# First tile of the experts: last four row blocks by one-hot products, and first-layer products with high weights first

## What was changed

The first tile is loaded after the scatters of the first eight blocks. The rows of the other four blocks are added to it on TensorE: for each block a 0/1 matrix `hot` (slot number equal to the token's place) is formed, on GpSimd for blocks 8 and 9 and on VectorE for 10 and 11, and the block's rows are multiplied by it into the same PSUM banks into which the loaded rows were turned. GpSimd's scatters of blocks 8 to 11 wait for the tile's load. The products that kept TensorE's clock up there go away. ScalarE rounds the first weights of expert 0 between its work for the last blocks; VectorE writes the tile's low part before the low parts of the weights. In every expert's first layer all 64 products with high weights come before the 32 with low weights, and only these wait for the low weights.

```diff
@@ constants
+C_SLOT = C_ID2 + P + HD
+    small[:, C_SLOT:C_SLOT + TILE] = np.arange(TILE)[None, :] + 1
+HOT = 4
@@ SyncE
             for q in range(4):
                 load_w1(0, q)
+            sp.dma_start(slots[:, :], small[:, C_SLOT:C_N]).then_inc(slots_in, 16)
...
-            for s in range(XRING):
-                sp.wait_ge(scattered[s], 16 * NB // XRING)
+            for j in range(NB - HOT):
+                sp.wait_ge(scattered[j], 16)
             sp.dma_start(xr[:, :, :], rows(xs, 0, TW).rearrange("(a p) n -> p a n", p=P)).then_inc(first_tile_in, 16)
+            for j in range(NB - HOT, NB):
+                sp.wait_ge(scattered[j], 16)
             sp.wait_ge(pads_ready, 1)
@@ GpSimd
             for g, (a, z) in enumerate(GROUPS):
+                if a == NB - HOT:
+                    pool.wait_ge(slots_in, 16)
+                    pool.wait_ge(places_read, g + 1)
+                    for j in range(a, z):
+                        pool.tensor_scalar(hot[:, j - a, :], slots[:, :], places[:, j, 0:1], None,
+                                           ALU.is_equal).then_inc(hot_early, 1)
+                    pool.wait_ge(first_tile_in, 16)
                 pool.wait_ge(pos_ready, g + 1)
...
-            pool.wait_ge(first_tile_in, 16)
+            for j in range(NB):
+                pool.wait_ge(scattered[j], 16)
@@ ScalarE
             for i in range(1, NB):
...
+                if i == NB - 2:
+                    hi(0, 0, w1h, 0)
                 if i % C < C - 1:
                     decay_state(i)
+            hi(0, 1, w1h, 0)
+            hi(0, 2, w1h, 0)
             kept(len(GROUPS) - 2)
             token_rows(NB - 1)
             kept(len(GROUPS) - 1)
...
-            for q in range(4):
-                hi(0, q, w1h, 0)
+            hi(0, 3, w1h, 0)
...
+            tile_hi(0, 0)
             act.wait_ge(route_ready, 1)
-            tile_hi(0)
@@ VectorE
+            def hot_rows(j, place):
+                dve.tensor_scalar(hot[:, j - (NB - HOT), :], slots[:, :], place, None, ALU.is_equal).then_inc(hot_late, 1)
...
                 dve.wait_ge(places_done, g + 1)
+                if z == NB:
+                    hot_rows(a, at[:, 0, 0:1])
                 dve.tensor_scalar(posi[:, a:z], at[:, :, 0], -1.0, None, ALU.add).then_inc(pos_ready, 1)
...
             count_places(last)
+            dve.wait_ge(slots_in, 16)
+            dve.wait_ge(places_read, last)
+            hot_rows(NB - 2, places[:, NB - 2, 0:1])
             read_places(last)
...
+            tile_lo(0, 0)
             for q in range(4):
                 lo(0, q, w1h, w1l, 0)
-            tile_lo(0)
@@ TensorE
+            def first_turned(dc):
+                return bank[:, dc // 2, dc % 2 * TW:(dc % 2 + 1) * TW]
+
+            def turn_first_rows():
+                pe.wait_ge(first_tile_in, 16)
+                for dc in range(DC):
+                    for th in range(TH):
+                        pe.matmul(first_turned(dc)[:, th * P:(th + 1) * P], xr[:, th, dc * P:(dc + 1) * P], ident,
+                                  start=(dc % 2 == 0 and th == 0), stop=False, is_transpose=True, skip_group_check=True)
+
+            def add_hot(j, dcs):
+                k = j - (NB - HOT)
+                pe.wait_ge(xrow_ready, j + 1)
+                if k < 2:
+                    pe.wait_ge(hot_early, k + 1)
+                else:
+                    pe.wait_ge(hot_late, k - 1)
+                for dc in dcs:
+                    last = pe.matmul(first_turned(dc)[:, 0:TILE], xrow[:, j, dc * P:(dc + 1) * P], hot[:, k, :],
+                                     start=False, stop=(j == NB - 1), skip_group_check=True)
+                    if j == NB - 1 and dc % 2:
+                        last.then_inc(tileT_done, 1)
+
             turn_fresh(last_g - 1)
             turn_places(last_g - 2)
             rows_and_gates(NB - 1)
-            keep_clock(2)
+            turn_first_rows()
+            add_hot(NB - 4, (0, 1))
             turn_fresh(last_g)
             turn_places(last_g - 1)
-            keep_clock(2)
+            add_hot(NB - 4, (2, 3))
+            add_hot(NB - 3, (0, 1))
             turn_places(last_g)
...
-            keep_clock(BUSY)
-            pe.wait_ge(first_tile_in, 16)
-            turn_tile()
+            add_hot(NB - 3, (2, 3))
+            add_hot(NB - 2, range(DC))
+            add_hot(NB - 1, range(DC))
...
-                    pe.wait_ge(w_lo, 8 * e + 4)
+                    pe.wait_ge(w_hi, 8 * e + 4)
                     pe.wait_ge(xl_ready, 2 * g + 2)
                     for fb in range(FB):
...
                         for dc in range(DC):
-                            pe.matmul(to, w1h[:, dc, at], xh[:, dc, 0:TILE], start=(dc == 0), stop=False)
-                            pe.matmul(to, w1h[:, dc, at], xl[:, dc, 0:TILE], start=False, stop=False)
-                            last = pe.matmul(to, w1l[:, dc, at], xh[:, dc, 0:TILE], start=False, stop=(dc == DC - 1))
+                            pe.matmul(to, w1h[:, dc, at], xh[:, dc, 0:TILE], start=(dc == 0 and fb % 2 == 0), stop=False,
+                                      skip_group_check=True)
+                            pe.matmul(to, w1h[:, dc, at], xl[:, dc, 0:TILE], start=False, stop=False, skip_group_check=True)
+                    pe.wait_ge(w_lo, 8 * e + 4)
+                    for fb in range(FB):
+                        to, at = hidden(fb)
+                        for dc in range(DC):
+                            last = pe.matmul(to, w1l[:, dc, at], xh[:, dc, 0:TILE], start=False, stop=(dc == DC - 1),
+                                             skip_group_check=True)
```

More of the change, by code:

```diff
@@ L39 @@
 WARM = 6
-BUSY = 16
 BETWEEN = 2
@@ L63 @@
 C_ID2 = C_HALVES + TH * MAXH
-C_N = C_ID2 + P + HD
+C_SLOT = C_ID2 + P + HD
+C_N = C_SLOT + TILE
 L_CAUSAL, L_KD, L_CG = 0, P, P + H
@@ L131, in sem @@
             return ctx.enter_context(nc.semaphore(name))
-        cst = sb("cst", [P, C_N])
+        cst = sb("cst", [P, C_SLOT])
         ident = cst[:, C_ID:C_ID + P]
@@ L183, in build_kernel @@
         zero = sb("zero", [P, 2 * D])
+        slots = sb("slots", [P, TILE])
+        hot = sb("hot", [P, HOT, TILE])
         table_warm = sb("table_warm", [E, 1])
@@ L232, in build_kernel @@
         lead_in, ydec_in, small_in, gate_in = sem("lead_in"), sem("ydec_in"), sem("small_in"), sem("gate_in")
+        slots_in, hot_early, hot_late = sem("slots_in"), sem("hot_early"), sem("hot_late")
         turned_in = [sem(f"turned_in{s}") for s in range(RING)]
@@ L426, in _ @@
             sp.dma_start(ydec[:, :], decay[:, L_N:]).then_inc(ydec_in, 16)
-            sp.dma_start(cst[:, :], small).then_inc(small_in, 16)
+            sp.dma_start(cst[:, :], small[:, 0:C_SLOT]).then_inc(small_in, 16)
             by_pair = wgate.rearrange("(m a p) e -> p a m e", p=P, a=2)
@@ L629, in _, with hi @@
             decay_state(0)
+            def hi(e, q, into, second):
+                act.wait_ge(raw_in[q], 32 * e + 16 * second + 16)
+                dst = into[:, 2 * q:2 * q + 2, :].rearrange("p a n -> p (a n)") if second else into[:, q, :]
+                act.activation(dst, raw[:, q, :], ACT.Copy).then_inc(w_hi, 1)
             for i in range(1, NB):
@@ L640, in _, with tile_hi @@
             kept(len(GROUPS) - 1)
[L643 to L646, removed]
-            for q in range(4):
-                hi(0, q, w1h, 0)
-            def tile_hi(g):
+            hi(0, 3, w1h, 0)
+            def tile_hi(g, turned=4):
                 for j in range(2):
                     act.wait_ge(tileT_done, 2 * g + j + 1)
-                    act.activation(xh[:, 2 * j:2 * j + 2, :].rearrange("p a n -> p (a n)"), bank[:, 4 + j, :],
+                    act.activation(xh[:, 2 * j:2 * j + 2, :].rearrange("p a n -> p (a n)"), bank[:, turned + j, :],
                                    ACT.Copy).then_inc(xh_ready, 1)
@@ L968, in lo, with tile_lo @@
                 dve.tensor_tensor(part(low), raw[:, q, :], part(high).bitcast(F32), ALU.subtract).then_inc(w_lo, 1)
-            def tile_lo(g):
+            def tile_lo(g, turned=4):
                 for j in range(2):
@@ L973, in tile_lo @@
                     dve.wait_ge(xh_ready, 2 * g + j + 1)
-                    dve.tensor_tensor(part(xl), bank[:, 4 + j, :], part(xh).bitcast(F32), ALU.subtract).then_inc(xl_ready, 1)
+                    dve.tensor_tensor(part(xl), bank[:, turned + j, :], part(xh).bitcast(F32), ALU.subtract).then_inc(xl_ready, 1)
             dve.tensor_copy(seq_row[:, 0:1], bank[0:1, 6, 2 * E - 1:2 * E]).then_inc(seq_step, 1)
+            tile_lo(0, 0)
             for q in range(4):
                 lo(0, q, w1h, w1l, 0)
-            tile_lo(0)
             def prob_link(ins, n):
@@ L1281, in keep_clock @@
                 for _ in range(n):
-                    pe.matmul(bank[:, 0, 0:2 * P], ident, cst[:, 0:2 * P], start=True, stop=True)
+                    pe.matmul(bank[:, 2, 0:2 * P], ident, cst[:, 0:2 * P], start=True, stop=True)
```

(17 more changed lines are left out.)

## The program it belongs to

```python
def _attn_ref(q, k, v):            # stage 1: linear attention with decay, 8 heads
    for t in range(S):
        state = gamma * state + k[:, :, t] (x) v[:, :, t]
        y[:, :, t] = scale * q[:, :, t] @ state

def _moe_ref(x, w_gate, w_local, w1, w2):      # stage 2
    logits = x @ w_gate                        # E = 8
    local_gate = sigmoid(x @ w_local)
    for b in range(B):
        prev_e = -1
        for s in range(S):
            fresh_e = argmax(logits[b, s])
            e = fresh_e if s == 0 or local_gate[b, s] < 0.5 else prev_e
            prev_e = e
            h = maximum(x[b, s] @ w1[e], 0.0)          # 512 -> 1024
            out[b, s] = softmax(logits[b, s])[e] * (h @ w2[e])   # 1024 -> 512

def _moe2_ref(...):                # stage 3: four attention experts, top 2 mixed
```

## Baseline

| what | value |
|---|---|
| time, median of 3 | 431.49 us (429.73 to 431.5) |
| profiled execution: time, span | 432.68 us, 431.1 us |
| granted TensorE clock, mean of the span | 0.992 |
| busy, share of the span: PE / PEld | 95% / 84% |
| busy: DVE / ACT / POOL | 58% / 53% / 18% |
| chain that ended last: PE / DVE / DMA / issue / ACT | 77% / 6% / 6% / 4% / 2% |
| DMA, mean over the span | 181 GB/s, 78.15 MB |

### Its profile

One profiled execution on the slowest core, in us unless ns is written; L12 is line 12 of the kernel. 1 busy time (PEld: TensorE's weight loads), 2 busy tenths in 40 slices (PEclk: granted clock), 3 DMA queues, 4 the chain that ended last, 5 costly groups with the idle time before them and its releaser, 6 DMA issues.

```text
span 431.1 us, 9669 instructions
## 1 busy us (share of the span) xinstructions
PE 408.7 (95%) x3284; PEld 362.5 (84%) x3285; DVE 250.6 (58%) x492; ACT 228.8 (53%) x505; POOL 77.9 (18%) x99
## 2 busy tenths in 40 slices
PE   6998987999999999999999999799999899999986
PEld 5887775797989899999989898699887789988875
DVE  1676778668564747464646464436877441686740
ACT  4866674146645546464636363234766363476643
POOL 1011113101010101010000002610397300035330
PEclk9999999899999999999999999989999999999999
DMA  8968698699776767776757932622200030220003
GB/s 273 365 196 277 229 382 304 234 300 318 232 278 220 278 236 269 243 258 257 247 201 255 332 132 56 208 76 74 75 2 1 3 123 24 73 73 0 0 0 146
DMA packets 32522, 78.15 MB, mean 181 GB/s; under 512 B 3881, under 2 KB 4009, under 8 KB 32497
## 3 DMA queue, kind: packets, MB, share of 16 engines
q1 hardware_dynamic: 25953, 59.40, 40.5%
q0 software_dynamic: 4080, 14.16, 9.9%
q10 hardware_dynamic: 2464, 4.27, 2.7%
HBM read 56.29 MB, written 18.38 MB: 173 GB/s over the span
## 4 chain that ended last, share of the span: by engine, by line
PE 77%; DVE 6%; DMA 6%; issue 4%; ACT 2%; SPq 2%; another core or an unknown queue 1%; POOL 1%; DVEq 0%; ACTq 0%; POOLq 0%
PE bank L1343 6%; PE bank L1345 6%; PE bank L1344 6%; PE bank L1330 6%; PE bank L1329 6%; PE bank L1328 6%; PE bank L1455 5%; PE bank L1438 4%; PE bank L1418 3%; DMA raw<-in_w 3%; PE bank L1391 3%; PE bank L1390 3%; PE bank L1392 3%; PE bank L1422 2%; PE bank L1189 2%
## 5 line engine op out<-in xcount | busy, mean ns | idle before, releaser
L1328 PE MATMUL bank<-xh,w1h 128*128 128x240 f32 x256 | 70.2, 274 | 0.5 <-DVE xl L974 0.5
L1330 PE MATMUL bank<-xh,w1l 128*128 128x240 f32 x256 | 70.1, 274 | 0.0
L1329 PE MATMUL bank<-xl,w1h 128*128 128x240 f32 x256 | 70.1, 274 | 0.0
L968 DVE TENSOR_TENSOR w2l<-raw,w2h 128x1024 fp32r<-128x1024 f32 x32 | 37.2, 1220 | 43.4 <-ACT w2h L646 40.8
L646 ACT ACTIVATE w2h<-raw 128x1024 fp32r<-128x1024 f32 x32 | 31.6, 1050 | 51.0 <-PE bank L1345 45.1
L1343 PE MATMUL bank<-w2h,hh 128*128 128x512 f32 x128 | 50.7, 396 | 0.5 <-DVE hl L1027 0.5
L1345 PE MATMUL bank<-w2h,hl 128*128 128x512 f32 x128 | 49.9, 390 | 0.0
L1344 PE MATMUL bank<-w2l,hh 128*128 128x512 f32 x128 | 49.8, 389 | 0.0
L561 POOL TENSOR_SCALAR att<-att,stat,mixw 128x128 f32<-128x128 f32 (+5 forms) x48 | 34.2, 720 | 85.8 <-DVE stat L1136 85.8
L1328 PEld LDWEIGHTS bank<-xh,w1h 128*128 128x128 f32 x256 | 48.6, 190 | 1.2 <-DVE xl L974 0.9
L1329 PEld LDWEIGHTS bank<-xl,w1h 128*128 128x128 f32 x256 | 48.6, 190 | 0.3
(11 more groups left out here) (172 smaller groups left out, 881.4 us busy)
## 6 DMA issues: line engine op xcount, KB each, us to landing
raw<-in_w SPq DMA_DIRECT2D x64, 512.0 KB, 5.4
xr<-tokens_by_expert POOLq DMA_DIRECT2D x8, 512.0 KB, 4.0
tokens_by_expert<-zero POOLq DMA_DIRECT2D x7, 512.0 KB, 5.6
outputs_by_expert<-zero SPq DMA_DIRECT2D x7, 480.0 KB
kt_in<-in_kT SPq DMA_DIRECT2D x12, 256.0 KB
q_in<-in_qT SPq DMA_DIRECT2D x12, 256.0 KB
out<-osb SPq DMA_DIRECT2D x12, 256.0 KB, 2.0
v_in<-in_vR SPq DMA_DIRECT2D x11, 256.0 KB, 3.9
```

Source lines behind the costliest of these rows:

```text
L968: dve.tensor_tensor(part(low), raw[:, q, :], part(high).bitcast(F32), ALU.subtract).then_inc(w_lo, 1)
L1328: pe.matmul(to, w1h[:, dc, at], xh[:, dc, 0:TILE], start=(dc == 0), stop=False)
L1329: pe.matmul(to, w1h[:, dc, at], xl[:, dc, 0:TILE], start=False, stop=False)
L1330: last = pe.matmul(to, w1l[:, dc, at], xh[:, dc, 0:TILE], start=False, stop=(dc == DC - 1))
```

## Forecast, written ahead of the run

The second weights' load was taken to release the second layer; its landing 0 to 2.3 us later through the late reload, passed on unchanged by the TensorE-bound later experts, led to a forecast of 432.6 us, range 428.8 to 436.0.

## Measured

Run time went up by 2.5%.

| | before | after |
|---|---|---|
| median | 430.06 us (10 runs, 428.44 to 431.55) | 441.04 us (10 runs, 438.04 to 442.25) |
| ratio, 95% interval | | 1.0246 [1.022, 1.0272] |
| span of the profiled execution | 431.1 us | 440.7 us |
| granted TensorE clock, mean | 0.992 | 0.977 |

What follows compares the result with a forecast made beforehand.

Steps and rivals of the forecast that it cites:

- a term of 0 to 2.3 us lost: Second weights' last load: out near 90 instead of 84.3, landing at 96 to 98 against 95.7 us.
- same: The outcome that the kernel's time stays the same, given chance 0.42, against faster 0.24 and slower 0.34.
- what bounds the stretch: Before the second layer at 98.64 us two strands end together: TensorE's first layer and the second weights' load.
- a late reload would carry the last choice, the last scatter, the pads and the splits with it: Before the last choice, TensorE handles the reloaded rows; that step moves from 71.94 to about 75.5 us, later steps with it.
- an earlier first layer pays little by itself: Expert 0: an earlier first layer pays only as far as the second weights come earlier; 2 us if on time.
- the load of the second weights releases the second layer: Second layer at 98.64 us: released by weights whose last load goes out at 84.31 and takes 11.38 us.
- the scatter of block 7 lands 4.9 us after its issue: Ahead of the tile's early reload: the eighth scatter, issued at 62.38 us, lands near 67.3.
- the queueing on the reload: The reload queues behind the clears, DMA engines full until about 71 us, and lands at 73 to 74.
- last load of the second weights was to go out near 90: Second weights' last load leaves near 90 instead of 84.3 us, into a shorter queue, landing at 96 to 98.
- the turning at 1.0 us: TensorE turns the reloaded rows before the last choice, taking 1.0 us; two added products take 1.0 us more.
- a row of 8.74 us: Sixteen clock-keeping products of 256 columns on TensorE from 74.70 us, used to price one-hot products at 0.51 us each.
- a delay of the splits of the first weights: VectorE's splits come later; with everything on time, the second weights loaded after them land near 93.7 us, 2 us gained.

## Looking back

### Why the prediction was wrong

The prediction was 432.6 us, between 428.8 and 436.0: about 1 us more than the 431.49 us of the kernel before, by a term of 0 to 2.3 us lost, with "same" as the likeliest outcome. Measured were 441.04 us against 430.06, ratio 1.0246.

**The main cause.** The changed kernel reloads the first tile behind the scatter of block 7 (the eighth), at a time when 3.4 MB of clears (seven writes of zeros to the outputs table, 480 KB each) fill the DMA engines. That scatter lands 10.6 us after its issue, so the reload lands at 76.4 and everything that follows is late: the last choice is turned at 80 us instead of 72, the second weights are loaded from 90 instead of 82, the second layer of expert 0 starts at 105.1 instead of 98.6. TensorE stands 6.2 us for the reload and works at half clock behind that. The number that shows it: with nothing but the clears moved into the first stage, the changed kernel took 431.58 us instead of 441.04, while the same move left the kernel before at 430.17 us (430.06 as it was). The late link also shows by itself: in that run the scatter landed after 3.4 instead of 10.6 us.

**Right in part: what bounds the stretch.** It was said that a late reload would carry the last choice, the last scatter, the pads and the splits with it, and that an earlier first layer pays little by itself. So it went. Freed of the late reload, the tile's first product came at 80.9 instead of 86.2, 5.3 us earlier, and the second layer only 1.5 us earlier than in the kernel before with the same early clears. The later experts passed the loss on unchanged: 170.8 us against 168.1 from the first to the last second layer, the 2.7 us all in the first products. But it was also said that the load of the second weights releases the second layer. In the changed kernel VectorE ends together with that load. Where the load came earlier, VectorE alone decided: with products in the wait for the reload, ScalarE rounded the last quarter of the weights from 98.21 instead of 101.99, and the second layer still started at 103.86, since VectorE was splitting these weights until 103.2; with the clears early, the last quarter was rounded from 91.70 and VectorE was done only at 95.8.

**Wrong: the scatter of block 7 lands 4.9 us after its issue, near 67.3, and the reload at 73 to 74.** This is the step that failed. The 4.9 us was the median of seven scatters between 52 and 98 us, some issued into full DMA engines and some into idle ones. This one was issued at 62.4, under the clears; for its own stretch the trace of the kernel before says 9.1 us. In that kernel nothing waited for it, so the delay was invisible in the time. The prediction put the queueing on the reload, about 6 us from 67.3 to its landing: there was none there (3.58 us), all of it was on the scatter before it (10.6 us). The two errors partly cancel, which is luck, and the reload landed at 76.4, 2.4 to 3.4 us later than said. In the changed kernel the packets themselves were late: of the 160 of the scatters of blocks 6 and 7, issued at 60.84 and 62.11, 16 moved before 66 us, 129 from 66 to 70 and 15 after that; with the clears early all 160 had moved by 66. The Trainium skill, "DMA: Bandwidth & Descriptors", section "Queues, rings and completion order", says that each DMA engine takes turns between queues a whole packet at a time, and that a semaphore's increment is written only after all earlier writes of that engine, in any of its queues. By that rule a small scatter behind large clears can end as late as they do; the trace agrees (10.6 us under the clears, 3.0 to 3.4 without), though no run here tells how much each part of the rule adds.

**How the rest of the miss adds up.** From the reload on, the prediction's own sum goes on like this. The last choice was to be turned at 75.5 and was turned at 80.0: 1.6 us of that is the half clock in the turning and the two products, the rest the reload. The last load of the second weights was to go out near 90 and to land at 96 to 98; it went out at 93.45, took 8.5 us and landed near 102. With the 3 us that lay between that landing and the second layer in the kernel before, the prediction has the second layer at 99 to 101; it started at 105.1, 4 to 6 us later. The half clock behind the second stand adds 2.7 us. Together that is 7 to 9 us of the 8.4 by which 432.6 fell short.

**Missing: TensorE's clock.** The sum had the turning at 1.0 us, the price of the full clock, and two products at 1.0 us, read off a row of 8.74 us of which more than a third ran at half clock; at the full clock two took 0.81 us. Behind the stand of 6.2 us they took 1.97 and 1.60 us. With eleven products put into that wait the kernel took 438.18 us, 2.9 us less; the trace places 1.7 us of it in the turning and the two products. The second stand, 3.3 us before the second layer, made the layer's first products 0.43 instead of 0.23 us each and cost 2.7 us between the first and the last second layer. The Trainium skill, "TensorE: Matmul & The Clock Gate", Part 1, says that the clock goes to half after the engine has been idle; the trace agrees for the second stand, with TensorE idle from 101.8 to 105.06 and the clock at 0.50 from 104.5. The first fall came otherwise: at 70.3, as the stand began, behind four microseconds in which TensorE was busy for 2.98 us; the stand only kept the clock low, for with products in that wait it was back by 74 (0.99 from 72 to 74). In the kernel before, the clock was at 0.50 from about 74.5 to 77.9 with no stand over 0.9 us ahead of it.

**Undersized: the new order on VectorE.** Writing the tile's low part ahead of the weights' low parts was counted only as a delay of the splits of the first weights. It also opens the first layer before the second weights can be ready, so TensorE stands between the layers. With the weights' low parts first again, and all else as changed, the kernel took 437.69 us: 3.4 us back. The trace shows where: TensorE then stood 3.0 us ahead of the first layer, and not ahead of the second, and the time from the first to the last second layer was 167.9 instead of 170.8 us. With the clears early and the new order kept, TensorE still stands ahead of the second layer, and the same time is 170.7 us.

**What the other runs ruled out.** That TensorE waits in a bad place is not the main matter: with the turning and all one-hot products behind the last places the kernel still took 438.91 us, since tile, splits and second weights hang on the same reload. The added products are not it either: they are still there in the 431.58 us of the kernel with early clears, where ten of them took 4.32 us in a row. What moving clears can also spoil was seen with them directly behind the reload: the scatter was quick (3.0 us), the last scatter took 7.7 us, and the time was 435.41 us.

**Left open.** Whether the change with early clears differs from the kernel before with the same is not settled: 431.58 and 430.17 us, with overlapping intervals of their ratios. The early clears together with the old order on VectorE, which might keep the clock before the second layer, were not tried. So it is not shown that the change can gain anything.

### What to carry to other kernels

When a transfer that nothing waited for is made the start of a new chain, read its landing time in its own stretch of the trace, not from a median over stretches with full and with idle DMA engines; here a small write under bulk writes landed 9.1 to 10.6 us after its issue, and 3.0 to 3.4 us once the bulk writes were out of its way. Bulk writes with no hurry, such as clears, belong where no short transfer that others wait for lies behind them. And when TensorE reaches a wait 5 us earlier and then stands there, it may pay for that in clock what it gained in time: here 2.8 us lost for 1.5 won.

### What the runs showed of the hardware

The scatter of one block (256 KB) landed 2.7 to 3.4 us after its issue with the DMA engines free, and 9.1 to 10.6 us under 3.4 MB of clears issued on another queue, at a DMA share of 0.94 to 1.0 up to 70 us. Its packets moved late too: under the clears 10% of those of two scatters had moved by 66 us, without them all. The reload of 512 KB, issued when the clears had nearly drained, landed in 3.6 us. The granted clock fell to 0.50 at 70.3, as the first stand began, and stayed there while TensorE was busy again from 76.4 to 80.5. In the second stand, which began at 101.8, it was 1.00 up to 104.25 and 0.50 from 104.5, before TensorE took up work at 105.06; some 6 us of work at 0.50 followed, from 105 to 111. In the kernel before it was 0.50 from about 74.5 to 77.9 while TensorE was busy; from 66 to 74 it had been busy for 5.4 of 8 us, with no stand over 0.9 us.
